# A fused mLSTM, soft-MoE and Sinkhorn-MoE kernel: another order of the early loads, and the first placed rows in halves

## Chip, cores and metric

One core of one Trainium2 chip, one launch. The metric is the device time of the whole program in microseconds. Every time below is of that core.

## What is computed

Three stages feed each other. The first is a gated recurrence over 768 steps for 4 batches of 8 heads with head dimension 40, the second a soft mixture of 8 experts over the 3072 resulting rows of 320, the third a Sinkhorn-balanced mixture of 8 experts:

```python
for t in range(S):                       # S = 768
    m_new = np.maximum(f_gate[:, :, t] + m, i_gate[:, :, t])
    f_stab = np.exp(f_gate[:, :, t] + m - m_new)
    i_stab = np.exp(i_gate[:, :, t] - m_new)
    C = f_stab[:, :, None, None] * C + i_stab[:, :, None, None] * np.einsum('bhd,bhe->bhde', vt, kt)
    n = f_stab[:, :, None] * n + i_stab[:, :, None] * kt
    h_tilde = np.einsum('bhde,bhe->bhd', C, qt)
    denom = np.maximum(np.abs(nq), 1.0)  # nq = n . qt
    o = 1.0 / (1.0 + np.exp(-o_gate[:, :, t]))
    y[:, :, t] = o * h_tilde / denom
# x: [3072, 320]. Soft MoE: slots = softmax(x @ phi) by column, relu(slots @ w1[e]) @ w2[e], combined by row.
# Main MoE: P = exp(x @ w_gate - max), 8 rounds of row and column scaling;
#           out = sum over e of P[:, e] * (relu(x @ w1[e]) @ w2[e])
```

## The kernel before, in words

The program is raw: each engine has its own instruction stream, and semaphores written out by hand order them. It has three parts, `attention_*`, `middle_*` and `experts_*`, one function for each engine.

The attention part works on 24 groups. A chunk is 128 time steps (6 of them, `NC`), a group is one batch in one chunk, and group i is batch i % 4 in chunk i // 4. Queries and keys of a group (lines 257, two loads, 320 KB) and keys and values in natural layout (line 263, one load, 372 KB) go to one of four slots (`SLOTS`). In `attention_pe` the round of iteration i spreads the decay exponents of group i + 2 (line 540), makes the scores of group i + 1 (line 553), then for group i takes what comes across from the state (line 597), what comes from within the chunk (line 607), the chunk's share of the state (line 627), turns an x tile (line 568) and turns the group's sums back (line 615). ScalarE takes the exponentials (line 434) and opens the output gates in place in x (lines 398, 400); GpSimd masks them (line 327), weighs the values (line 341) and multiplies the opened gates into the result (line 360); VectorE weighs the scores (line 826), scales, sums and normalizes (lines 847 to 882). The scores of group i + 1 wait until VectorE has weighed group i.

The input and forget gates are scanned along time by VectorE in three ranges of chunks, `PHASES = ((0, 1), (1, 3), (3, NC))`. `gates_scan` of range 0 comes first, range 1 in iteration 0, and range 2 in steps over iterations 3 to 8: its first scan, `scan_max(2)` (line 723, 384 columns), stands in iteration 3 behind the weighing of group 4. A range is loaded by `load_gate` (line 241): for each of the two gates four loads, one for a batch, whose source repeats the eight heads four times (`KINDS`) by a broadcast dimension that comes first. SyncE loads the forget gate's ranges between its other loads, ScalarE issues all three ranges of the input gate, twelve loads, before it does anything else. `cum_of[0]`, the rows of range 0 placed by head, is made by one VectorE instruction (line 816), for which TensorE's first spread waits (line 534).

SyncE issues every other load of this part in the order of `attention_sp`. Before the loop: gates, groups 0 to 3, the output gates of chunk 0 (`load_o`, line 249) and the last gate range. In the loop, iteration i waits until group i's slot is free (lines 289, 291), loads group i + 4, and then the rest: output gates of chunks 1 and 2 at i = 0 and of chunks 3 to 5 at i = 3, `phi` and `w_gate` at i = 2, and in every iteration one of the 24 pieces of the soft MoE's first layer `s_w1` (line 306). `middle_sp` then loads the second layer `s_w2` (line 1006), the main layers' `m_w1` and the first two `m_w2` (`raw`, lines 1033, 1040), which GpSimd splits (lines 1058, 1060) before TensorE's main loop. That loop (lines 952 to 964) fills the rest of the program.

```python
for i in range(NG):
    if i + SLOTS < NG:
        sp.wait_ge(sem("within_done"), i + 1)
        if i < NCS:
            sp.wait_ge(sem("share_ready"), i + 1)
        load_queries(i + SLOTS)
        load_values(i + SLOTS)
```

Of the kernel before, what the change touches and what calls it, by code (L numbers as in the profile page):

```python
# [6 lines left out]
ALU = mybir.AluOpType  # L7
ACT = mybir.ActivationFunctionType
F32 = mybir.dt.float32
# [3 lines left out]
P = 128  # L13
# [4 lines left out]
T = 128  # L18
# [23 lines left out]
def pipeline(nc, gates, qk_t, nat, o_nat, phi, s_w1, s_w2, w_gate, m_w1, m_w2, out):  # L42
# [200 lines left out]
    def attention_sp(sp):  # L243
        load_gate(sp, 0, 0)

        def load_o(phase):

            lo, hi = PHASES[phase]
            sp.dma_start(x[:, :, :].rearrange("p (b c) d -> p b (c d)", c=NC)[:, :, lo * DM:hi * DM],
                         o_nat[:, :, lo:hi, :].rearrange("b p c d -> p b (c d)")).then_inc(sem(f"o_in{phase}"), 16)  # L250
# [26 lines left out]
        load_gate(sp, 0, 2)  # L277
        load_values(3)

# [7 lines left out]
# [4 lines that stand above are left out]
                    sp.wait_ge(sem("share_ready"), i + 1)  # L291
                load_queries(i + SLOTS)
                load_values(i + SLOTS)
            if i == 0:
                load_o(1)
            if i == 2:
                load_gate_weights()
            if i == 3:
                load_o(2)
            e, k = i // NK, i % NK  # L300
            k0, ks = KCH[k]
            if e == NE // 2 and k == 0:
                sp.wait_ge(sem("rows_split"), 6)
                sp.wait_ge(sem("cols_turned"), 2)
            dst = s_w1_t[e // 2][:, 2 * (e % 2) + k, :] if k < 2 else s_w1_t[e // 2][LOW * (e % 2):LOW * (e % 2) + ks, 4, :]
            sp.dma_start(dst, s_w1[e, k0:k0 + ks, :]).then_inc(sem("s_w1_early"), 16)
# [86 lines left out]
    def attention_act(act):  # L393
        def open_gate(i):

            act.wait_ge(sem(f"o_in{over_phases(i // B)}"), 16)
# [83 lines left out]
        for phase in range(len(PHASES)):  # L480
            load_gate(act, 1, phase)
# [45 lines left out]
    def attention_pe(pe):  # L527

        def spread(i):
# [3 lines left out]
            if i == 0:  # L533
                pe.wait_ge(sem("cum_placed0"), 1)
            elif i % B == 0:
                pe.wait_ge(sem("cum_placed"), c)
            for a in range(2):
                if i >= 1:
# [152 lines left out]
    def attention_dve(dve):  # L691
# [108 lines left out]
        def gates_scan(p):  # L800
# [15 lines left out]
        dve.tensor_tensor(cum_of[0][:, :, :], m_rows[:, 0:T].bitcast(F32).unsqueeze(1).to_broadcast([P, H, T]),  # L816
                          head_mask[:, :].unsqueeze(2).to_broadcast([P, H, T]), ALU.mult).then_inc(sem("cum_placed0"), 1)
# [806 lines left out]
```

## Time and profile before

| what | before |
|---|---|
| median of 3 timed runs | 986.59 us (985.78 to 986.62) |
| the profiled execution's own time | 983.16 us |
| its span | 981.5 us |
| TensorE busy | 963.6 us, 98% of the span |
| VectorE busy | 521.7 us, 53% |
| ScalarE busy | 350.5 us, 36% |
| GpSimd busy | 175.6 us, 18% |
| DMA | 71.97 MB, mean 73 GB/s |

Engines: PE is TensorE (PEld its weight load), DVE VectorE, ACT ScalarE, POOL GpSimd, SP SyncE; a q behind a name is that engine's queue of DMA issues. L553 is line 553 of the kernel. "PEclk" is the granted TensorE clock as a share of full speed. In a timeline each row begins with start and duration in us and may end with the idle time of the engine ahead of it and what ended that. Times are counted from the span's start.

### The profile page before, as it was taken

How to read it: one execution, taken by the hardware profiler on the slowest of the kernel's cores; microseconds unless marked ns; L12 is line 12 of the kernel's file. 1: busy time of each engine (PE TensorE's matmuls, PEld its weight loads, DVE VectorE, ACT ScalarE, POOL GpSimd, SP SyncE). 2: the span in 40 equal slices, each digit the busy share in tenths (PEclk: the TensorE clock that was granted, in tenths of full speed). 3: DMA queues.
4: the chain of work that ended last, by engine and by line, in shares of the span. 5: the costliest groups of instructions: out<-in, count | busy, mean ns of one | idle time of the engine just before them, and what ended most of it. 6: DMA issues, size and time to landing. Idle time of an engine off the chain costs nothing.

```text
span 981.5 us, 19463 instructions
## 1 busy us (share of the span) xinstructions
PE 963.6 (98%) x7347; PEld 904.8 (92%) x7347; DVE 521.7 (53%) x1067; ACT 350.5 (36%) x753; POOL 175.6 (18%) x162
## 2 busy tenths in 40 slices
PE   8899999999999999999999999999999999999998
PEld 4678876588999999999999999999999999999997
DVE  6699866155564444545444444444444444444544
ACT  4566651232333333333333333333333333333332
POOL 4578742302023100210030003000300030000000
PEclk9899999999999999999999999999999999999999
DMA  6887779980002000200020002000200010000111
GB/s 190 244 264 228 228 230 371 307 251 1 1 1 75 2 0 0 76 1 0 1 75 0 0 0 75 0 0 0 75 0 0 10 64 0 0 0 22 40 40 61
DMA packets 23967, 71.97 MB, mean 73 GB/s; under 512 B 3632, under 2 KB 7984, under 8 KB 21872
## 3 DMA queue, kind: packets, MB, share of 16 engines
q1 hardware_dynamic: 23488, 70.94, 23.0%
q8 instruction: 31, 0.51, 0.2%
q10 hardware_dynamic: 432, 0.39, 0.2%
q14 instruction: 16, 0.13, 0.0%
HBM read 63.72 MB, written 3.93 MB: 69 GB/s over the span
## 4 chain that ended last, share of the span: by engine, by line
PE 93%; DMA 4%; SPq 1%; DVE 1%; POOL 0%; issue 0%; ACT 0%; DVEq 0%; POOLq 0%
PE bank L964 23%; PE bank L962 23%; PE bank L963 23%; PE bank L952 9%; DMA qk<-in_qk_t 4%; PE bank L553 2%; PE bank L607 2%; PE bank L597 2%; PE bank L1215 1%; PE bank L615 1%; PE bank L1175 1%; PE bank L1194 1%; PE bank L525 1%; PE bank L568 1%; PE bank L540 1%; PE bank L1205 1%
## 5 line engine op out<-in xcount | busy, mean ns | idle before, releaser
L976 DVE SCALAR_TENSOR_TENSOR h_lo<-bank,h_hi 128x384 fp32r<-128x384 f32 x512 | 285.5, 558 | 365.9 <-ACT h_hi L971 365.6
L963 PE MATMUL bank<-w_lo,h_hi 128*128 128x320 f32 x1536 | 474.7, 309 | 0.0
L964 PE MATMUL bank<-w_hi,h_lo 128*128 128x320 f32 x1536 | 474.1, 309 | 0.0
L962 PE MATMUL bank<-w_hi,h_hi 128*128 128x320 f32 x1536 | 474.1, 309 | 0.0
L971 ACT ACTIVATE h_hi<-bank 128x384 fp32r<-128x384 f32 x512 | 251.3, 491 | 509.5 <-PE bank L952 509.5
L962 PEld LDWEIGHTS bank<-w_hi,h_hi 128*128 128x128 f32 x1536 | 288.8, 188 | 0.0
L964 PEld LDWEIGHTS bank<-w_hi,h_lo 128*128 128x128 f32 x1536 | 288.3, 188 | 0.0
L963 PEld LDWEIGHTS bank<-w_lo,h_hi 128*128 128x128 f32 x1536 | 288.3, 188 | 0.0
L952 PE MATMUL bank<-cT,a_buf 128*128 (+1 forms) x512 | 174.1, 340 | 0.0
L952 PEld LDWEIGHTS bank<-cT,a_buf 128*128 128x128 f32 x512 | 96.3, 188 | 3.9 <-issue 3.8
L1482 POOL CAST w_hi<-raw 128x2560 fp32r<-128x2560 f32 x6 | 13.9, 2322 | 452.5 <-DMA raw<-in_m_w 452.5
L1504 DVE SCALAR_TENSOR_TENSOR acc<-bank,prob,acc 128x320 f32 (+1 forms) x171 | 92.5, 542 | 2.9 <-PE bank L964 2.9
L327 POOL TENSOR_SCALAR_AFFINE_SELECT decay<-decay 128x512 f32<-128x512 f32 x48 | 33.0, 710 | 33.2 <-ACT decay L434 33.2
L553 PEld LDWEIGHTS bank<-qk 40*128 40x128 f32 x384 | 24.1, 193 | 14.3 <-DMA qk<-in_qk_t 7.7
L826 DVE TENSOR_TENSOR wts<-bank,decay 128x512 f32<-128x512 f32 x48 | 30.7, 680 | 7.6 <-PE bank L553 7.6
L1484 POOL TENSOR_TENSOR w_lo<-raw,w_hi 128x2560 fp32r<-128x2560 f32 x6 | 34.5, 5756 | 0.5
L553 PE MATMUL bank<-qk 40*128 40x128 f32 x384 | 28.8, 291 | 5.8 <-DMA qk<-in_qk_t 5.8
L434 ACT ACTIVATE decay<-bank 128x512 f32<-128x512 f32 x48 | 26.0, 594 | 10.9 <-POOL vw L341 7.1
L607 PE MATMUL bank<-wts,nat 128*64 128x128 f32 x384 | 27.1, 285 | 0.0
L525 PE MATMUL bank<-ones 128*128 128x256 f32 (+1 forms) x64 | 24.7, 516 | 1.1 <-POOL ones L309 1.1
L607 PEld LDWEIGHTS bank<-wts,nat 128*64 128x64 f32 x384 | 21.2, 140 | 4.7 <-DVE wts L826 1.5
L441 ACT ACTIVATE vT<-bank 128x512 f32<-128x512 f32 x24 | 14.3, 596 | 30.7 <-PE bank L607 30.6
(181 smaller groups left out, 544.2 us busy)
## 6 DMA issues: line engine op xcount, KB each, us to landing
s_w<-in_s_w SPq DMA_DIRECT2D x8, 1280.0 KB, 7.3
raw<-in_m_w SPq DMA_DIRECT2D x8, 1280.0 KB, 5.7
nat<-in_nat SPq DMA_DIRECT2D x24, 372.0 KB, 7.2
s_w<-in_s_w SPq DMA_DIRECT2D x16, 512.0 KB, 8.2
m_w<-in_m_w SPq DMA_DIRECT2D x8, 1024.0 KB, 15.1
qk<-in_qk_t SPq DMA_DIRECT2D x48, 160.0 KB
out<-acc SPq DMA_DIRECT2D x8, 480.0 KB, 2.8
s_w<-in_s_w SPq DMA_DIRECT2D x8, 256.0 KB, 8.0
```

The lines of the kernel that those rows point to most:

```text
L327: pool.affine_select(out=decay[i % 2][:, a, :, :], in_=decay[i % 2][:, a, :, :], compare_op=ALU.is_ge, fill=0.0, base=0, pattern=[[0, PAIR ...
L525: pe.matmul(dst[:, 0:blocks * P], ones[:, :], ones[:, :].unsqueeze(1).to_broadcast([P, blocks, P]), start=True, stop=True)
L553: last = pe.matmul(ps_qk[a][:, n, :], now[rows, 1, n, :], now[rows, 0, n, :], start=True, stop=True)
L607: last = pe.matmul(ps_vT[LOW * a:LOW * a + LOW, n, :], nt[i % SLOTS][:, end - LOW:end], wts[i % 2][:, a, n, :], start=True, stop=True)
L952: pe.matmul(bank[6 + j % 2][:, 0:TB], a_buf[par][:, j * P:(j + 1) * P], cT[:, bass.ds(tb * TB, TB)], start=True, stop=True).then_inc(sem(" ...
L962: pe.matmul(dst, h_hi[j % HBUF][:, cols], w2_hi[par][:, j, :], start=j == 0, stop=False)
L963: pe.matmul(dst, h_hi[j % HBUF][:, cols], w2_lo[par][:, j, :], start=False, stop=False)
L964: last = pe.matmul(dst, h_lo[j % HBUF][:, cols], w2_hi[par][:, j, :], start=False, stop=j == FJ - 1)
L971: act.activation(h_hi[j % HBUF][:, :], bank[6 + j % 2][:, 0:TB], ACT.Relu).then_inc(sem("hi_done"), 1)
L976: dve.scalar_tensor_tensor(h_lo[j % HBUF][:, :], bank[6 + j % 2][:, 0:TB], 0.0, h_hi[j % HBUF][:, :].bitcast(F32), ALU.max, ALU.subtract). ...
L1484: pool.tensor_tensor(w2_lo[nxt][:, :, :], raw[nxt][:, :, :], w2_hi[nxt][:, :, :].bitcast(F32), ALU.subtract)\
L1504: dve.scalar_tensor_tensor(dst, bank[TPB * bank_par + ti][:, 0:DM], prob_flat[:, bass.ds(g * (NE + 1) + e, 1)], dst, ALU.mult, ALU.add).th ...
```

## The change

The output gates are loaded one chunk at a time, chunk 0 where it was and the others in iterations 2, 5, 9, 13 and 17. The pieces of `s_w1` begin in iteration 4 instead of 0, one an iteration, and two an iteration in the last four. Both gates' last range is loaded by SyncE, in iteration 1 behind the loads of group 5; ScalarE issues only ranges 0 and 1. The first placed rows are made in two halves by head, and TensorE's first two spread matmuls wait for one half each.

```diff
--- before.py
+++ after.py
@@ -243,11 +243,10 @@
     def attention_sp(sp):
         load_gate(sp, 0, 0)
 
-        def load_o(phase):
-
-            lo, hi = PHASES[phase]
-            sp.dma_start(x[:, :, :].rearrange("p (b c) d -> p b (c d)", c=NC)[:, :, lo * DM:hi * DM],
-                         o_nat[:, :, lo:hi, :].rearrange("b p c d -> p b (c d)")).then_inc(sem(f"o_in{phase}"), 16)
+        def load_o(c):
+
+            sp.dma_start(x[:, :, :].rearrange("p (b c) d -> p b c d", c=NC)[:, :, c, :],
+                         o_nat[:, :, c, :].rearrange("b p d -> p b d")).then_inc(sem(f"o_in{c}"), 16)
 
         def load_queries(i):
 
@@ -274,8 +273,17 @@
         load_values(2)
         load_o(0)
         load_queries(3)
-        load_gate(sp, 0, 2)
         load_values(3)
+
+        def load_first_layer(piece):
+
+            e, k = piece // NK, piece % NK
+            k0, ks = KCH[k]
+            if e == NE // 2 and k == 0:
+                sp.wait_ge(sem("rows_split"), 6)
+                sp.wait_ge(sem("cols_turned"), 2)
+            dst = s_w1_t[e // 2][:, 2 * (e % 2) + k, :] if k < 2 else s_w1_t[e // 2][LOW * (e % 2):LOW * (e % 2) + ks, 4, :]
+            sp.dma_start(dst, s_w1[e, k0:k0 + ks, :]).then_inc(sem("s_w1_early"), 16)
 
         def load_gate_weights():
 
@@ -291,19 +299,18 @@
                     sp.wait_ge(sem("share_ready"), i + 1)
                 load_queries(i + SLOTS)
                 load_values(i + SLOTS)
-            if i == 0:
-                load_o(1)
+            if i == 1:
+                for j in range(2):
+                    load_gate(sp, j, 2)
             if i == 2:
                 load_gate_weights()
-            if i == 3:
-                load_o(2)
-            e, k = i // NK, i % NK
-            k0, ks = KCH[k]
-            if e == NE // 2 and k == 0:
-                sp.wait_ge(sem("rows_split"), 6)
-                sp.wait_ge(sem("cols_turned"), 2)
-            dst = s_w1_t[e // 2][:, 2 * (e % 2) + k, :] if k < 2 else s_w1_t[e // 2][LOW * (e % 2):LOW * (e % 2) + ks, 4, :]
-            sp.dma_start(dst, s_w1[e, k0:k0 + ks, :]).then_inc(sem("s_w1_early"), 16)
+                load_o(1)
+            if i >= 5 and i % B == 1 and i // B + 1 < NC:
+                load_o(i // B + 1)
+            if i >= B:
+                load_first_layer(i - B)
+            if i >= NG - B:
+                load_first_layer(i)
 
     def attention_pool(pool):
         pool.memset(ones[:, :], 1.0).then_inc(sem("ones_ready"), 1)
@@ -393,7 +400,7 @@
     def attention_act(act):
         def open_gate(i):
 
-            act.wait_ge(sem(f"o_in{over_phases(i // B)}"), 16)
+            act.wait_ge(sem(f"o_in{i // B}"), 16)
             o = x[:, tile_of(i), :]
             act.activation(o, o, ACT.Tanh, scale=0.5).then_inc(sem("gate_tanh"), 1)
             act.wait_ge(sem("gate_tanh"), i + 1)
@@ -477,7 +484,7 @@
             act.activation(eal[:, lo - 1:lo + 1, :], src[:, n * P:n * P + BH].rearrange("p (c h) -> p c h", h=BH // 2), ACT.Exp)\
                .then_inc(sem("eal_ready"), 1)
 
-        for phase in range(len(PHASES)):
+        for phase in range(2):
             load_gate(act, 1, phase)
         pick_batch(0)
         pick_batch(1)
@@ -530,12 +537,12 @@
 
             c = i // B
             pe.wait_ge(sem("batch_picked"), i + 1)
-            if i == 0:
-                pe.wait_ge(sem("cum_placed0"), 1)
-            elif i % B == 0:
+            if i > 0 and i % B == 0:
                 pe.wait_ge(sem("cum_placed"), c)
             for a in range(2):
-                if i >= 1:
+                if i == 0:
+                    pe.wait_ge(sem("cum_placed0"), a + 1)
+                else:
                     pe.wait_ge(sem("exp_ready"), 2 * (i - 1) + a + 1)
                 pe.matmul(ps_cum[a], a_one[i % 2][:, :], cum_of[c % 2][:, a * PAIRS:(a + 1) * PAIRS, :],
                           start=True, stop=True).then_inc(sem("cum_spread"), 1)
@@ -813,8 +820,10 @@
         rows_of_biases(0)
         dve.wait_ge(sem("rows_split"), 2)
         dve.wait_ge(sem("head_masked"), 1)
-        dve.tensor_tensor(cum_of[0][:, :, :], m_rows[:, 0:T].bitcast(F32).unsqueeze(1).to_broadcast([P, H, T]),
-                          head_mask[:, :].unsqueeze(2).to_broadcast([P, H, T]), ALU.mult).then_inc(sem("cum_placed0"), 1)
+        for a in range(2):
+            half = slice(a * PAIRS, (a + 1) * PAIRS)
+            dve.tensor_tensor(cum_of[0][:, half, :], m_rows[:, 0:T].bitcast(F32).unsqueeze(1).to_broadcast([P, PAIRS, T]),
+                              head_mask[:, half].unsqueeze(2).to_broadcast([P, PAIRS, T]), ALU.mult).then_inc(sem("cum_placed0"), 1)
 
         def weigh(i):
```

## Rows read from the trace of the kernel before

**Rows 1.** Windows: us; busy us (instructions) of PE, PEld, DVE, ACT, POOL; PEclk, DMA share, GB/s

```profile
41.36:49.01 7.65, 7.65 (x66) 6.66 (x66) 3.74 (x8) 2.10 (x7) 1.75 (x4) 0.62 0.95 252
43.53:65.96 22.43, 20.13 (x260) 16.90 (x260) 19.48 (x42) 12.57 (x32) 13.19 (x17) 0.92 0.94 277
49.01:53.99 4.98, 4.98 (x66) 4.19 (x65) 4.83 (x11) 3.22 (x10) 3.39 (x5) 1.00 1.05 370
49.01:66.11 17.10, 14.65 (x212) 12.22 (x212) 15.89 (x35) 11.05 (x29) 13.09 (x17) 1.00 0.92 277
62.10:152.50 90.40, 87.48 (x1130) 71.85 (x1126) 72.36 (x175) 55.62 (x139) 60.46 (x77) 1.00 0.78 233
198.50:981.50 783.00, 778.18 (x5233) 768.73 (x5231) 388.75 (x765) 252.68 (x515) 67.05 (x20) 1.00 0.08 26
```

**Rows 2.** Timeline of TensorE, 0 to 42 us

```profile
1.07 9.64 PE L525 MATMUL bank<-ones 128*128 128x512 f32 x16 [1.07 <-POOL ones L309]
11.53 0.69 PE L540 MATMUL bank<-cum_of,a_one 128*128 128x512 f32 x2 [0.83 <-ACT a_one L452]
...
21.51 1.16 PE L553 MATMUL bank<-qk 40*128 40x128 f32 x16 [1.10 <-DMA qk<-in_qk_t]
...
27.30 1.16 PE L553 MATMUL bank<-qk 40*128 40x128 f32 x16 [1.19 <-DMA qk<-in_qk_t]
...
41.36 2.08 PE L553 MATMUL bank<-qk 40*128 40x128 f32 x16 [2.90 <-DMA qk<-in_qk_t]
```

**Rows 3.** Timeline of SyncE, the issues of 11 to 28 us

```profile
11.46 0.35 SPq L263 DMA_DIRECT2D nat<-in_nat  x1
...
13.60 4.68 SPq L241 DMA_DIRECT2D gate<-in_gates  x4
18.32 0.45 SPq L263 DMA_DIRECT2D nat<-in_nat  x1
...
20.27 0.35 SPq L263 DMA_DIRECT2D nat<-in_nat  x1
20.67 0.43 SPq L249 DMA_DIRECT2D x<-in_o_nat  x1
...
27.17 0.35 SPq L263 DMA_DIRECT2D nat<-in_nat  x1
```

**Rows 4.** DMA issues, a window for each of those loads: KB, us to landing

```profile
nat<-in_nat SPq DMA_DIRECT2D x1, 372.0 KB, 11.0
...
nat<-in_nat SPq DMA_DIRECT2D x1, 372.0 KB, 12.8
...
nat<-in_nat SPq DMA_DIRECT2D x1, 372.0 KB, 14.1
...
x<-in_o_nat SPq DMA_DIRECT2D x1, 1280.0 KB, 18.0
...
nat<-in_nat SPq DMA_DIRECT2D x1, 372.0 KB, 16.0
```

**Rows 5.** Timeline of ScalarE, its first issues

```profile
0.81 8.84 ACTq L241 DMA_DIRECT2D gate<-in_gates  x12
```

**Rows 6.** Timeline of VectorE: placed rows, the range of 384 columns, normalizing

```profile
9.83 1.23 DVE L816 TENSOR_TENSOR cum_of<-m_rows,head_mask 128x1024 fp32r<-128x1024 f32 x1
...
36.03 2.29 DVE L723 TENSOR_TENSOR_SCAN gate<-gate,gate,gate 128x384 f32<-128x384 f32 x1
...
39.63 0.77 DVE L882 TENSOR_TENSOR scaled_num<-numden,absden 128x320 f32<-128x320 f32 x1
...
58.14 1.21 DVE L753 TENSOR_TENSOR_SCAN gate<-gate,gate 128x384 f32<-128x384 f32 x1
```

**Rows 7.** Timeline of GpSimd, then of TensorE: the first main w2

```profile
187.42 5.60 POOL L1060 TENSOR_TENSOR w_lo<-raw,w_hi 128x2560 fp32r<-128x2560 f32 x1
...
198.38 0.31 PE L962 MATMUL bank<-w_hi,h_hi 128*128 128x320 f32 x1
```

**Rows 8.** Timeline of TensorE, 66 us

```profile
66.11 0.52 PE L568 MATMUL bank<-ident,x 128*128 128x128 f32 x3 [1.07 <-DVE logit L833]
```

## The prediction

> **What bounds the kernel now.** I read the windows first. From 198.5 us to the end TensorE is busy 778 of 783 us at full clock while the DMA engines are 0.08 busy, and from 62.1 to 152.5 it is busy 87.5 of 90.4 [rows 1]. Nothing in the change shortens TensorE's work there, so whatever it wins or loses lies ahead of 62 us and is carried to the end by TensorE's program order. I call the start of the score matmuls (line 553) of group i T(i). In the early stretch TensorE waits at T(2), T(3) and T(5) for the queries' load: 1.1, 1.2 and 2.9 us [rows 2]. The round that begins with T(5), 41.36 to 49.01, runs at a mean granted clock of 0.62, down to 1.2 GHz in part; the round takes 7.65 us where group 6's, with the same 66 matmuls at full clock, takes 4.98 [rows 1]. So the loads, not the arithmetic, set T(5).
>
> The queue's price list comes from issue plus time to landing [rows 3, 4]. Values of group 2 land at 11.46 + 11.0 = 22.5, of group 3 at 31.1, of group 4 at 34.4, the output gates of chunks 1 and 2 at 38.7, values of group 5 at 43.2. The landings follow the order of issue. One group's queries and values cost 34.4 - 31.1 = 3.3 us; two output-gate chunks 4.3, so one 2.15; between the values of groups 2 and 3 lie one chunk, a group and the four SyncE gate loads of the last range: 8.6 - 2.15 - 3.3 leaves 3.1 us for these four. Between 38.7 and 43.2 a group and a piece of s_w1: 1.2 for the piece.
>
> **The change part by part.**
>
> *ScalarE issues four gate loads fewer.* Its twelve took 8.84 us [rows 5], so four are 2.9. Its first real work, picking batch 0, stood behind the issues and a table load, and TensorE waited 0.83 us for it [rows 2], though its rows stood at 9.8, where VectorE goes on to the placed sums [rows 6]. With the issues ending 2.9 us sooner, picking starts with its rows at 9.9. The placed sums took 1.23 us in one piece, from 9.83 [rows 6]; the first of two halves (0.65 us) frees TensorE's first spread at 10.5, and the second follows 0.65 later, beside the first matmul. TensorE's filler ends at 10.7 and becomes the limit: the spread that began at 11.53 [rows 2] starts at 10.75. Gain 0.8 us. The added wait and the added VectorE instruction cost nothing there: what is queued behind them on VectorE, weighing group 0, waits for score matmuls that stand behind the spread anyway.
>
> *The queue before T(5).* ScalarE's four loads leave (3.1 us, taken from the SyncE four, which are alike), so values of group 2 land at 19.4. SyncE's four leave too, chunks 1 and 2 and the first piece of s_w1. Chunk 0: 21.6; group 3: 24.9; group 4: 28.2; group 5: 31.5, as against 43.2. The queries land about 1 us ahead of their values. Then T(2) = 20.4 (the old 21.51 less its wait) - 0.8 = 19.6, with queries there at 18.4. T(3) is 4.6 us of TensorE work later, at 24.2; queries 3 come at 23.9, and VectorE, whose first scan no longer waits for the second gate range but is nearly full, allows 24.4. I take 24.4, against 27.30. From 27.30 TensorE had 11.1 us of work without a wait, to 38.46 where the idle time ahead of 41.36 begins [rows 2], so T(5) = 35.5, queries 5 long there. T(6) could be 5.0 later, 40.5.
>
> *The last gate range goes behind group 5's loads, all eight of its loads on SyncE.* Here the change adds a wait. SyncE passes group 1's share at about 23.1 and issues queries and values to 25, then the eight gate loads; at 1.17 us each (4.68 for four, [rows 3]) that is until 34.4, and group 6's loads, the gate weights and chunk 1 stand behind them on SyncE, which the queue covers. They land after 31.5: the eight cost 2 x 3.1 = 6.2, so 37.7. VectorE comes to their scan (line 723) right behind weighing group 4. That was at 36.03 [rows 6], and is 2.9 earlier now, 33.1. It waits 4.6 us. Queued behind this wait are the normalizing of group 3, the weighing of group 5 (for which T(6) waits), and behind the first GpSimd's group 3 output. The scan of this width took 2.29 beside a GpSimd operation, while the other scan of that width took 1.21 [rows 6]; I take 1.2, as GpSimd will have gone idle. Normalizing came right behind it: from the scan's end, 38.3, to 40.4, where its last instruction ends [rows 6], is 2.1; a little of that was a wait, so 1.9. Weighing group 5 starts at 37.7 + 1.2 + 1.9 = 40.8 and T(6) = 42.1, against 49.01.
>
> *VectorE then sets the pace.* From weighing group 5 (43.53) to the kept logits (65.96) it was busy 19.5 of 22.4 us [rows 1]. Without its gaps it ends at 40.8 + 19.5 = 60.3; TensorE turned an x just after this, at 66.11, having waited 1.07 us for it [rows 8]. Now it does so at 60.4: 5.7 us earlier. TensorE alone would be there sooner: between T(6), 49.01, and 66.11 it was busy 14.65 us [rows 1], so 42.1 + 14.65 = 56.8. If the clock falls again in the 1.6 us idle ahead of T(6), the round costs 7.65 for 4.98 and this is 59.4: still hidden behind VectorE. Queries 6 and 7 land at about 40 and 46 (37.7 + 3.3, then weights, a chunk and 3.3), inside T(6) and T(7) near 47.1.
>
> *Output gates by chunk, from group 2's, 5's, 9's, 13's and 17's loads on.* Same bytes, 2.15 us each; chunk 1 lands at about 44, and is wanted when ScalarE opens group 4's gates at about 46. From 62.1 to 152.5 the DMA engines are 0.78 busy [rows 1]: 20 us spare, against 6.5 for the three chunks of that stretch. Nothing, or with no cover 2 us each.
>
> *s_w1.* The four pieces that leave the start pay there (counted). At the end nine pieces instead of five stand behind group 23: 4 x 1.2 to 1.7 = 5 to 7 us more queue, but 5.7 us earlier. What stands behind is second- and main-layer weights. The tightest is the split of the first main w2: done at 193.0, wanted at 198.4 [rows 7], 5.4 us of slack, with every issue before it earlier too. I cost it at nothing.
>
> Sum: -5.7 us. The profiled execution took 983.16 (span 981.5), so 977.5; the median of the timed runs is 986.59, which gives 980.9.
>
> Why would eight small loads, 384 KB, cost 6 us? The four SyncE loads are 192 KB for 3.1 us, where 2.15 us moved 640 KB [rows 3, 4]: the rows say they use few engines. The rule behind it: the Trainium skill, DMA: Bandwidth & Descriptors, in the section on why a DMA increments its semaphore by 16, says that an access pattern's slowest dimension sets how many engines a load gets, up to 16. The gate loads' source begins with a dimension of 4 (KINDS), so four engines. The trace agrees with 3.1 us where an even spread at 252 GB/s [rows 1] would take 0.8.
>
> **Bounds.** The eight gate loads, 384 KB, at the 252 GB/s of the stretch from 41.36 [rows 1]: 1.6 us, landing 33.1. At SyncE's issue pace, 9.4: landing 40.9, and 1.1 more if the scan takes 2.3. I take 6.2, because it is the same load in the same queue.
>
> **The rivals.**
> 1. *No new wait.* The gates land by 34. Then VectorE scans at 33.1 to 34, weighs group 5 by 37.1, and the turned x of 66.11 comes at 55.8 to 56.7 (TensorE alone: 40.5 + 14.65 = 55.2): a gain of about 9.7 us, 976.9. For it: the engines are not all equally loaded and the eight may overtake. Against: the price list. Chance 0.15.
> 2. *Smaller gain.* The eight at issue pace: 1.5 to 2.5 us, 984.6; or VectorE's early work keeps T(3) late. Chance 0.15.
> 3. *Slower: the last gate range lands too late.* One mechanism: it decides at a landing of 43.4 (no gain); from 45.4 on it is slower by 2. At 1.8 us each, over twice the list's price, the eight end at 45.9, VectorE weighs group 5 at 49.0 and TensorE, idle from 40.5, turns the x at 68.6: slower by 2.5, 989.1. Against: SyncE's own pace of 1.17 us bounds what was seen. Chance 0.07.
> 4. *The change does not reach the end.* The s_w1 pieces moved behind group 23 delay the w2 split by their full 5 to 7 us with no gap to take them up: the gain is eaten at 198 us, 986. Chance 0.08.
> The forecast has 0.55.
>
> **How the numbers follow.** 0.2% is 2 us, about what a measurement of this kernel can tell from none. Faster by more: forecast and rival 1, most of rival 2: 0.79. Same: 0.13 (rival 4, the rest of 2). Slower: 0.08. Range: from just inside the earliest bound (rival 1), 977.0, to the latest, 985.1: landing 40.9 and a slow scan leave 1.4 us of gain.
>
> **What would show it.** T(2) near 19.6, T(3) 24.4, T(5) 35.5 without a wait for queries. VectorE's line 723 of 384 columns waiting some 4 to 5 us for the gate loads and starting near 37.7; T(6) near 42 released by VectorE; the x behind the kept logits turned near 60.4. No wait in the windows from 150 to 200 us. It is wrong if line 723 does not wait, if T(5) still waits for queries, or if an early gain at 60 us is gone at 198 us.

## The result and the profile after

| what | before | after |
|---|---|---|
| median of the timed runs | 986.6 us (985.78 to 986.62) | 976.6 us (974.82 to 978.3) |
| ratio after to before, 95% interval | | 0.9902 (0.988 to 0.9925) |
| the profiled execution's own time | 983.16 us | 976.47 us |
| its span | 981.5 us | 974.8 us |
| TensorE busy | 963.6 us, 98% | 962.1 us, 99% |

One more timed execution of before, 3309.73 us, is not counted in its median; nothing on record says why it was so long. The change made the kernel faster by 10.0 us, 1.0%. The forecast was 5.7 us, 980.9; the time lies 0.4 us below the low end of the range, 977.0. The two profiled executions differ by 6.7 us.

TensorE's timeline after, where it answers to [rows 2, 8] (start, duration, and at the end the idle time ahead and what ended it; L560 is the old L553):

```profile
10.05 1.01 PE L547 MATMUL bank<-cum_of,a_one 128*128 128x512 f32 x2
...
19.19 1.16 PE L560 MATMUL bank<-qk 40*128 40x128 f32 x16
...
24.15 1.16 PE L560 MATMUL bank<-qk 40*128 40x128 f32 x16 [0.36 <-DVE wts L835]
...
35.25 1.16 PE L560 MATMUL bank<-qk 40*128 40x128 f32 x16
...
40.24 1.16 PE L560 MATMUL bank<-qk 40*128 40x128 f32 x16
...
57.77 0.52 PE L575 MATMUL bank<-ident,x 128*128 128x128 f32 x3 [1.71 <-DVE logit L842]
```

The three waits for the queries' load are gone. Score matmuls start at T(2) = 19.19 (21.51 before), T(3) = 24.15 (27.30), T(5) = 35.25 (41.36) and T(6) = 40.24 (49.01). The only wait ahead of a score matmul that is shown up to T(6) is 0.36 us for VectorE's weights, and the turned x waits for the kept logits, as before.

VectorE's timeline after: the placed rows in halves and the last range's first scan [rows 6].

```profile
9.21 1.29 DVE L825 TENSOR_TENSOR cum_of<-m_rows,head_mask 128x512 fp32r<-128x512 f32 x2
...
34.04 1.12 DVE L730 TENSOR_TENSOR_SCAN gate<-gate,gate,gate 128x384 f32<-128x384 f32 x1 [1.07 <-DMA gate<-in_gates]
...
37.18 1.28 DVE L835 TENSOR_TENSOR wts<-bank,decay 128x512 f32<-128x512 f32 x2
```

SyncE's issues around the eight gate loads, then a window on each of two loads of values and on chunk 1's output gates (KB, us to landing):

```profile
18.56 0.35 SPq L262 DMA_DIRECT2D nat<-in_nat  x1
...
23.53 0.35 SPq L262 DMA_DIRECT2D nat<-in_nat  x1
23.93 5.30 SPq L241 DMA_DIRECT2D gate<-in_gates  x8
...
33.64 0.59 SPq L248 DMA_DIRECT2D x<-in_o_nat  x1
```

```profile
nat<-in_nat SPq DMA_DIRECT2D x1, 372.0 KB, 10.7
...
nat<-in_nat SPq DMA_DIRECT2D x1, 372.0 KB, 5.4
...
x<-in_o_nat SPq DMA_DIRECT2D x1, 640.0 KB, 5.2
```

The values of group 3, issued at 12.62, land at 12.62 + 10.7 = 23.3; those of group 5 at 23.53 + 5.4 = 28.9, where they landed at 43.2 before [rows 3, 4]. The queue's backlog went from 16.0 us for that load to 5.4. SyncE passed the eight gate loads in 5.30 us, 0.66 each. The scan that needs them starts at 34.04, so they landed 5.1 us behind group 5's values. While they drain, the 16 DMA engines are only 0.25 busy, which is what four of them fully busy would give:

```profile
27.50:28.50 1.00, 1.00 (x17) 0.81 (x11) 1.00 (x3) 0.87 (x2) 0.09 (x1) 1.00 0.25 94
```

Windows of the trace after (us, busy us and instructions of PE, PEld, DVE, ACT, POOL, then PEclk, DMA share, GB/s):

```profile
37.18:57.62 20.44, 17.72 (x255) 14.57 (x254) 19.39 (x43) 14.58 (x38) 16.55 (x21) 1.00 0.85 244
58.00:149.70 91.70, 89.59 (x1124) 72.58 (x1122) 70.29 (x171) 53.50 (x135) 58.90 (x78) 1.00 0.89 261
190.60:193.20 2.60, 2.60 (x12) 2.47 (x12) 0.64 (x2) 0.49 (x1) 0.00 (x0) 0.55 1.07 361
193.20:974.80 781.60, 776.78 (x5223) 767.40 (x5221) 388.48 (x763) 252.25 (x514) 67.09 (x20) 1.00 0.08 26
```

Against windows of the trace before over the same work:

```profile
66.30:158.00 91.70, 89.59 (x1124) 72.63 (x1122) 69.67 (x171) 53.99 (x137) 59.13 (x78) 1.00 0.79 246
...
198.38:199.90 1.52, 1.52 (x12) 1.46 (x12) 0.83 (x2) 0.49 (x1) 0.00 (x0) 1.00 1.12 329
199.90:981.50 781.60, 776.78 (x5223) 767.39 (x5221) 388.04 (x763) 252.19 (x514) 67.05 (x20) 1.00 0.08 26
```

Here one can count where the 6.7 us come from. The turned x stands 66.11 - 57.77 = 8.34 us earlier; TensorE's busy time in the 91.7 us behind it is the same to the hundredth. The main loop starts at 190.61 instead of 198.38, 7.8 earlier, and its first twelve matmuls take 2.60 us instead of 1.52: the granted clock is 0.55 there, the end of a stretch at 1.2 GHz that began near 189.5. From there to the end both take 781.60 us. So the early part gave 8.3, and a stretch of 3.4 us at half clock that this execution had and the other had not took back 1.7.

### The profile page after: what moved, and what is told of

Read it like the earlier page. It is cut to its first block, busy times and chain, and to the rows that moved or that the text cites. A ratio compares the mean times of both kernels' runs of the same rounds, so it can differ in the third digit from the quotient of the medians.

```text
span 974.8 us, 19467 instructions
## 1 busy us (share of the span) xinstructions
PE 962.1 (99%) x7347; PEld 903.8 (93%) x7347; DVE 521.6 (54%) x1068; ACT 350.8 (36%) x753; POOL 176.2 (18%) x162
## 4 chain that ended last, share of the span: by engine, by line
PE 94%; DVE 3%; ACT 1%; issue 1%; ACTq 0%; POOL 0%; DMA 0%; DVEq 0%; POOLq 0%
PE bank L973 23%; PE bank L971 23%; PE bank L972 23%; PE bank L961 9%; PE bank L560 2%; PE bank L614 2%; PE bank L604 2%; PE bank L622 1%; PE bank L1224 1%; PE bank L547 1%; PE bank L1184 1%; PE bank L1203 1%; PE bank L532 1%; PE bank L575 1%; PE bank L1214 1%
## 5 line engine op out<-in xcount | busy, mean ns | idle before, releaser
L560 PEld LDWEIGHTS bank<-qk 40*128 40x128 f32 x384 | 23.3, 187 | 8.5 <-issue 8.5
L560 PE MATMUL bank<-qk 40*128 40x128 f32 x384 | 27.9, 285 | 0.4 <-DVE wts L835 0.4
L614 PEld LDWEIGHTS bank<-wts,nat 128*64 128x64 f32 x384 | 20.5, 136 | 4.6 <-DVE wts L835 1.5
L367 POOL TENSOR_TENSOR x<-scaled_num,x 128x320 f32<-128x320 f32 x24 | 21.8, 910 | 13.3 <-DVE scaled_num L891 11.3
```

The lines of the kernel that those rows point to most:

```text
L560: last = pe.matmul(ps_qk[a][:, n, :], now[rows, 1, n, :], now[rows, 0, n, :], start=True, stop=True)
L614: last = pe.matmul(ps_vT[LOW * a:LOW * a + LOW, n, :], nt[i % SLOTS][:, end - LOW:end], wts[i % 2][:, a, n, :], start=True, stop=True)
```

## The experiments

Each kernel was timed in several rounds beside the kernel before on the same chip; in the four groups of runs the median of before was 986.9, 985.9, 986.7 and 986.2 us. Each group ran on another chip, so between groups the ratios are to be compared, not the times.

**The kernel before, again.** No edit.

> The kernel before, unchanged, profiled a second time, because its profiled execution (983.2 us) was 3.4 us faster than the median of its timed ones (986.6). Theory 1 (the missing 3 to 4 us of the gain are TensorE clock): this profile again has the idle ahead of T(5) and a stretch at 1.2 GHz behind it, and a second such stretch, of some 5 to 7 us, that the first profile did not have; its own time is near 986.6. Theory 2 (the gap is in what lies around the profiled span, or chance): one low stretch of 6.8 us as before, own time near 983.2, and a median that scatters by 3 us.

985.31 us, ratio 0.9981 (0.9958 to 1.0005). More slow stretches than one were there, as theory 1 had it, but this profiled execution is also slower than the median. It is another sort than the first: own time 990.16. Windows of its two slow rounds and of the stretch where the main loop begins, then TensorE's waits:

```profile
38.67:46.70 8.03, 8.03 (x67) 7.15 (x67) 3.78 (x8) 2.84 (x8) 3.08 (x6) 0.57 0.94 254
60.02:67.90 7.88, 7.88 (x66) 7.05 (x67) 3.87 (x11) 2.46 (x6) 2.82 (x4) 0.59 0.60 157
199.00:250.00 51.00, 47.99 (x314) 39.54 (x314) 28.79 (x59) 13.16 (x28) 8.05 (x2) 0.93 0.36 102
```

```profile
38.67 1.67 PE L553 MATMUL bank<-qk 40*128 40x128 f32 x16 [2.37 <-DMA qk<-in_qk_t]
...
60.02 2.08 PE L553 MATMUL bank<-qk 40*128 40x128 f32 x16 [1.50 <-DMA qk<-in_qk_t]
...
226.75 4.48 PE L1215 MATMUL bank<-m_w,soT 128*32 128x512 f32 x24 [3.01 <-DVE acc L1371]
```

The queue went faster at first: T(2) and T(3) do not wait for queries here, and T(5) is at 38.67, not 41.36. T(8) waits 1.50 us, where the first profile has, in TensorE's timeline of before,

```profile
61.44 1.16 PE L553 MATMUL bank<-qk 40*128 40x128 f32 x16 [0.57 <-DMA qk<-in_qk_t]
```

So T(8) was bound by the queries' load in both executions. In b_again a round behind each of the two waits runs at a granted clock of 0.57 to 0.59 and takes 8 us instead of 5. Later the same stretch of 51 us holds 314 matmuls where the first profile had 358. The kernel before thus has its waits for queries, and its stretches at half clock, not in the same places in each execution: the first profile has four such waits, 5.8 us in all, and one slow stretch of 6.8 us; this one has two, 3.9 us, and four slow stretches, 20.5 us.

**One part alone, on the kernel before.** p_o loads the output gates by chunk with the new schedule; p_gates moves the last gate range behind group 5's loads; p_sw1 starts the pieces of `s_w1` in iteration 4, two an iteration at the end. The edits, shortened:

```diff
 p_o:      +if i == 2: load_o(1)    +if i in (5, 9, 13, 17): load_o(i // B + 1)
 p_gates:  +if i == 1: load_gate(sp, 0, 2); load_gate(sp, 1, 2)
           ScalarE: -for phase in range(3)  +for phase in range(2)
 p_sw1:    +if i >= B: load_first_layer(i - B)
           +if i >= NG - B: load_first_layer(i)
```

> The kernel before with the output gates loaded chunk by chunk at the places of the change, nothing else. Theory 1 (queue ahead of T(5)): the 4.3 us of chunks 1 and 2 leave, queries 5 land near 37, T(5) starts at 38.5 straight behind TensorE's work, no idle, so no low clock in its round: 2.9 + 2.7 = 5.5 us faster, 981. Rival (the gates and not the output gates hold the queue): T(5) stays above 40 and the gain is under 2 us, 985.

> The kernel before with only the last gate range moved, all eight loads on SyncE behind group 5's loads. Theory 1: T(2) and T(3) come about 2.5 us earlier, queries 5 land near 36 to 37; but the eight loads stand behind chunks 1 and 2 and two pieces of s_w1 and land at 42 or later, VectorE's line 723 waits for them for 8 us, and most of the early gain is lost: 984 to 986. Rival (moving the gates is what the gain comes from): 979 to 981.

> The kernel before with only the s_w1 pieces moved (from iteration 4 on, two in each of the last four). Theory 1: one piece of 1.2 us less ahead of T(5), which starts at 40.1 instead of 41.36: 985.3 if the clock still falls in the idle time of 1.6 us, 982.7 if it does not. Rival (the end of the part pays for it, nine pieces behind group 23): 986.6 or slower, with a wait at the first main w2 split.

| kernel | median us | ratio (95%) | T(5) | T(6) | kept logits |
|---|---|---|---|---|---|
| p_o | 980.45 | 0.9944 (0.9916 to 0.9971) | 36.7 | 41.7 | 59.6 |
| p_gates | 982.62 | 0.9945 (0.9924 to 0.9965) | 35.5 | 45.1 | 64.9 |
| p_sw1 | 977.72 | 0.9888 (0.9857 to 0.9918) | 39.7 | 46.3 | 63.3 |

"Kept logits" is where VectorE has copied them, 65.96 in the first profile of before. p_o alone gives 6.5 us, p_gates 4.3 and the `s_w1` pieces alone 9.2, about the whole gain: the parts overlap and do not add. For p_o that is what was expected; p_gates is 1.4 us better than its range, and p_sw1 5 us better than the theory and 9 better than the rival, so both missed it. The profiles of p_gates and p_sw1 are each the slowest of their runs (987.6 and 988.5), so the last three columns stand for slow executions of these two. In p_gates the price of the moved gates shows, VectorE first and TensorE behind it:

```profile
40.32 1.02 DVE L729 TENSOR_TENSOR_SCAN gate<-gate,gate,gate 128x384 f32<-128x384 f32 x1 [7.07 <-DMA gate<-in_gates]
```

```profile
45.12 2.08 PE L559 MATMUL bank<-qk 40*128 40x128 f32 x16 [4.55 <-DMA qk<-in_qk_t]
```

With the old loads still ahead of them the gates come 7 us late, and the queries of group 6, behind them in the queue, 4.6 us.

**p_sw1 again**, since one profiled run of it (988.5) stood far from its other four (976.5 to 982.5).

> The kernel before with only the s_w1 pieces moved, again: its five runs lay at 976.5 to 977.7 (clock 0.999 to 1.000) and at 982.5 and 988.5. Theory 1 (shorter idle time at T(5) often avoids the low clock): a profile at clock 0.999 has T(5) near 39 with an idle time under 2 us, a full-clock round behind it and T(9) near 62; the median is 977 to 981. Theory 2 (the first runs were chance): 983 to 985 with the low stretch behind T(5).

978.17 us (977.74 to 978.81), ratio 0.9908 (0.9885 to 0.9932), as theory 1 expected. TensorE's timeline, then the landing of group 5's values, issued at 24.54:

```profile
37.00 1.16 PE L560 MATMUL bank<-qk 40*128 40x128 f32 x16 [0.71 <-DMA qk<-in_qk_t]
41.98 1.16 PE L560 MATMUL bank<-qk 40*128 40x128 f32 x16
```

```profile
nat<-in_nat SPq DMA_DIRECT2D x1, 372.0 KB, 13.7
```

They land at 38.2, against 40.2 in b_again and 43.2 in the first profile. SyncE issued them at the same time as in b_again, 24.5, so it is the queue that got shorter and not SyncE that got there sooner. T(5) still waits 0.71 us, but its round runs at full clock, and nothing later waits for queries: kept logits at 58.9. The move of `s_w1` is nearly enough by itself: the kernel after, timed on the same chip in the same rounds, took 978.24 us (ratio 0.9913, below), which cannot be told from it.

**One part undone, on the kernel after.** Each is the reverse of its edit above (u_o, u_gates, u_sw1). g_late issues the eight gate loads one iteration later:

```diff
-            if i == 1:
+            if i == 2:
                 for j in range(2):
                     load_gate(sp, j, 2)
```

> The kernel after with the last gate range put back where it was (SyncE's four loads ahead of group 3's values, ScalarE's four in its twelve first issues); the rest of the change stays. Theory 1 (queue): T(2) and T(3) come 1 to 2 us later than after (20.4 to 21.5 and 25.5), T(5) near 36.5, and line 730 does not wait; since VectorE sets the pace from there, 976.5 to 978. Rival (the move of the gates carries the gain): 981 or more.

> The kernel after with the output gates put back (chunks 1 and 2 together in iteration 0, 3 to 5 in iteration 3). Theory 1: 4.0 us more in the queue ahead of group 5 and of the gates, T(5) unchanged near 35.3, but the gates land near 38, VectorE waits 5 us for them in line 723's place, T(6) near 42: 4 us slower than after, 980.6. Rival (TensorE alone sets the pace, VectorE's wait is hidden): 977.

> The kernel after with the s_w1 pieces put back to one an iteration from 0 on. Theory 1: 1.3 us more in the queue ahead of the gates, VectorE waits 2.4 us instead of 1.1: 0.5 to 1.3 us slower than after, 977 to 978; the stretch behind 150 us is no better, as it had no wait. Rival (the four pieces at the end cost something after): faster than after, 975.

> The kernel after with the eight loads of the last gate range one iteration later, behind group 6's loads. It prices the lateness alone. Theory 1 (VectorE sets the pace): they land near 37 instead of 34, VectorE waits 4 us instead of 1.1, and the x behind the kept logits turns some 2 to 3 us later: 979 to 980. Rival (slack on TensorE takes it up): 976.5 to 977.

| kernel | median us | ratio (95%) | scan's wait, start | T(6), wait | kept logits |
|---|---|---|---|---|---|
| after | 976.61 | 0.9902 (0.988 to 0.9925) | 1.07, 34.04 | 40.2, none | 57.6 |
| u_gates | 978.9 | 0.9929 (0.9909 to 0.9949) | none, 33.9 | 41.2, none | 58.6 |
| u_o | 980.88 | 0.9954 (0.993 to 0.9979) | 6.67, 40.19 | 43.6, 2.76 | 63.6 |
| u_sw1 | 980.19 | 0.995 (0.9933 to 0.9967) | 3.32, 36.25 | 40.8, 0.55 | 61.5 |
| g_late | 980.42 | 0.9947 (0.993 to 0.9964) | 4.46, 37.36 | 42.0, 1.75 | 62.0 |

The kernel after stands in this table with its first runs, from another chip. The interval of u_gates overlaps with its own, and its profile was its slowest run (986.0; the other four 975.8 to 979.3), with a wait of 1.47 us for queries at 130.7 and one of 1.77 us for the main layers' weights at 186.4 that the kernel after does not have. u_gates falls between its theory and its rival, u_o met its theory, u_sw1 is 2 to 3 us slower than expected and g_late 0.4.

The gates came late wherever more stood ahead of them, and that is my forecast's new wait, in p_gates and in three neighbours of the change. What it costs is not its length. In u_sw1 T(6) is 0.56 us later than in the kernel after and the kept logits 3.9. TensorE's timeline and the window of the round of T(6), then the same round after:

```profile
40.80 1.16 PE L557 MATMUL bank<-qk 40*128 40x128 f32 x16 [0.55 <-DVE wts L832]
43.70 1.64 PE L601 MATMUL bank<-state,qk 104*128 104x123 f32 x6 [1.73 <-DVE numden L862]
```

```profile
40.80:50.30 9.50, 7.76 (x65) 6.96 (x65) 7.52 (x17) 3.25 (x8) 3.46 (x6) 0.64 0.86 251
```

```profile
40.24:45.70 5.46, 5.10 (x68) 4.24 (x67) 5.26 (x14) 3.28 (x10) 3.78 (x5) 1.00 0.88 251
```

65 matmuls busy for 7.76 us at a granted clock of 0.64, where 68 took 5.10 at full clock. Idle time of 0.55 and 1.73 us was followed by 6.8 us at 1.2 GHz. u_o, g_late and p_gates show such a stretch at the same place, of 6.8, 6.8 and 10.2 us. So a wait here costs its own length and then 2.6 to 3.3 us more (g_late, u_o, u_sw1: what the kept logits are late beyond what T(6) is late).

**Is it the clock at T(5) alone?** b_fill puts three filler matmuls, whose results nothing uses, ahead of the scores of group 5, so that TensorE is not idle while it waits.

```diff
+            if i == 4:
+                pe.wait_ge(sem("sums_read"), i)
+                keep_busy(pe, 2, bank[4])
+                keep_busy(pe, 1, bank[4], 2)
             if i + 1 < NG:
                 scores(i + 1)
```

> The kernel before with filler matmuls (2.7 us, results unused) ahead of the scores of group 5, where TensorE idles 2.9 us for the queries. Nothing else moves, T(5) stays at 38.7 to 41.4. Theory 1 (idle time ahead of T(5) brings the stretch at 1.2 GHz): the round behind T(5) runs at full clock in 5.0 us, 2 to 3 us faster than before, 983.5 to 984.5, and the mean granted clock of the runs rises by 0.003. Theory 2 (the low clock comes whatever TensorE does there): no change, 986.5.

986.49 us, ratio 1.0002 (0.9984 to 1.002): nothing. T(5) is at 39.96 with 0.30 us of wait, T(6) at 45.99 with 0.97, and their rounds and T(7)'s run at full clock. Then, in TensorE's timeline and in the window behind it:

```profile
50.98 1.16 PE L553 MATMUL bank<-qk 40*128 40x128 f32 x16
...
62.51 2.08 PE L553 MATMUL bank<-qk 40*128 40x128 f32 x16 [4.67 <-DMA qk<-in_qk_t]
```

```profile
58.00:71.00 13.00, 8.49 (x66) 7.65 (x66) 5.07 (x14) 4.42 (x10) 3.75 (x5) 0.61 0.63 155
```

The wait is at T(8) now and brought the half clock with it. T(8) is at 62.5 here, at 61.4 and 60.0 in the two profiles of before: group 8's queries land about then whatever TensorE does at T(5). The theory "the clock behind T(5) is the cost" falls, and the measured time is its rival's for another reason than the rival gave: the clock did stay up behind T(5), but the loads are late again three groups on.

**Is it chunks 3 to 5 ahead of T(8)?** In the kernel before these 1920 KB are issued in iteration 3. b_o3 moves them to iteration 5, b_fill_o3 does so on top of b_fill.

```diff
-            if i == 3:
+            if i == 5:
                 load_o(2)
```

> The same move without the filler. Theory 1: the low clock behind T(5) stays, T(8) comes at 59 to 61 without a wait for queries, and the second low stretch that the second profile of before had at 59.6 goes with the idle time: 983 to 985. Rival (the filler alone explains b_fill_o3): no gain, 986.5.

> The filler of b_fill, and the load of the output gates of chunks 3 to 5 moved from iteration 3 to iteration 5, behind the queries of groups 8 and 9. b_fill kept the clock up behind T(5) and won nothing, and its profile shows T(8) waiting 4.7 us for queries 8. Theory 1 (in the kernel before, the queue binds at T(8) and not only at T(5), so time won between them is given back there): with 5.9 us less ahead of queries 8, T(8) comes near 57 to 58 without a wait and the run takes 981 to 983. Rival (something later gives it back): 986.

985.08 us, ratio 0.9992 (0.9974 to 1.001), and 985.09 us, ratio 0.9985 (0.9968 to 1.0002): neither can be told from before, and the 981 to 983 expected of b_fill_o3 missed. T(8) comes without a wait in both, and the x behind the kept logits at 64.5 and 63.9, some 2 us sooner than in the first profile of before, which the timed runs do not show. In b_fill_o3 T(5) to T(9) come at full clock, T(6) after a wait of 1.01 us, and then TensorE's timeline has

```profile
65.22 1.16 PE L553 MATMUL bank<-qk 40*128 40x128 f32 x16
72.80 1.16 PE L553 MATMUL bank<-qk 40*128 40x128 f32 x16 [2.52 <-DMA qk<-in_qk_t]
```

The wait is at T(10) now, with 3.4 us at half clock behind it: the lateness of the queue was passed on a second time.

**The kernel after, again.**

> The kernel after, unchanged, with more timed runs and a second profile. Theory 1 (the gain over the forecast is low-clock time that the change removes): the runs' mean granted clock is 0.997 to 1.000 against 0.992 for before, the median 976 to 977.5, and a run's time follows its clock. Theory 2 (chance of four runs): the median moves to 979 or more and the clock to 0.995.

978.24 us (976.29 to 982.01), ratio 0.9913 (0.9886 to 0.994): the median lies between the two theories, the clocks, 0.996 to 1.000, are those of the first. In its profile the scan waits 1.84 us instead of 1.07. T(6) = 40.2 as in the first, but behind it TensorE waits for VectorE longer, 1.29 us where it was 0.36:

```profile
42.67 1.30 PE L604 MATMUL bank<-state,qk 104*128 104x123 f32 x8 [1.29 <-DVE numden L865]
```

A stretch of 3.4 us at 1.2 GHz follows, T(7) is 48.0 instead of 45.65 and the kept logits 59.6. Gates 0.8 us later cost 2 us here: the kernel after stands close to the edge.

**Does the scan's wait cost anything in the kernel after?** g16_last lays out the last gate range on the host for all 128 rows, so that two loads bring it instead of eight.

```diff
+        if phase == 2:
+            eng.dma_start(dst[:, lo:hi], gates[j, :, lo:hi]).then_inc(sem(f"gates_in{phase}"), 16)
+            return
```

> The kernel after with the last gate range laid out on the host for all 128 rows and loaded by two loads of 128 rows instead of eight of 32; bytes into the chip's memory are the same. Theory 1 (eight loads on four engines cost 5 us): the scan of the last range finds its data, no wait in line 730's place, and group 6's loads land 3 to 4 us sooner; since VectorE waited only 1.1 us, 0.5 to 1 us faster than after. Rival (few engines cost nothing, the bytes do): the scan still waits for them at 33 to 34 us.

976.77 us (974.91 to 979.02), ratio 0.99 (0.9878 to 0.9922). SyncE's issues, a window on the second of the two loads, VectorE and TensorE:

```profile
23.96 1.03 SPq L240 DMA_DIRECT2D gate<-in_gates  x2
```

```profile
gate<-in_gates SPq DMA_DIRECT2D x1, 192.0 KB, 5.6
```

```profile
32.91 2.28 DVE L733 TENSOR_TENSOR_SCAN gate<-gate,gate,gate 128x384 f32<-128x384 f32 x1
```

```profile
57.78 0.41 PE L578 MATMUL bank<-ident,x 128*128 128x128 f32 x2 [1.71 <-DVE logit L845]
```

No wait, and in the profile nothing gained: the scan starts 1.1 us earlier, but takes 2.28 instead of 1.12, so it ends at 35.2 in both. GpSimd works beside it in either, from 32.5 to 34.4 on placing rows and from 34.3 on masking; only the scan that runs beside the first is slow. Kept logits at 57.6, as after. Beside the kernel after on the same chip (978.24) it is 1.5 us faster in the median, with intervals that overlap. It tells the price of small loads: the second of the two, issued at 24.43, landed at 24.43 + 5.6 = 30.0, 1.2 us behind group 5's values (28.8), where the eight took 5.1 us.

**The halves.** u_halves makes the first placed rows in one piece again.

> The kernel after with the first placed rows made in one piece. Theory 1: TensorE's first spread starts 0.4 to 0.5 us later (10.5 instead of 10.05) and all else follows, 0.4 us slower than after, not to be told from it in the timed runs (977 to 978.5). Rival (0 or the scan sets T(3) anyway): T(3) stays at 24.1.

977.31 us, ratio 0.9912 (0.9888 to 0.9936). First spread at 10.65 and T(0) at 11.3 instead of 11.0, kept logits at 57.9: 0.3 us, too little for the timed runs to tell.

**A version beyond the change.** best lays out all gate ranges on the host for 128 rows, one load for each gate and range; VectorE copies the kept logits before `shift_bias(2)` and `last_columns(2)`, and ScalarE opens group 6's gates behind its copy of turned values.

```diff
+        eng.dma_start(dst[:, lo:hi], gates[j, :, lo:hi]).then_inc(sem(f"gates_in{phase}"), 16)
...
+            if i >= 7 and i % B == 3:
+                keep_logits((i - 7) // B)
             if i == 7:
                 shift_bias(2)
                 last_columns(2)
```

> The kernel after with the gates of all three ranges laid out for 128 rows (one load for a gate and range instead of four), the kept logits of chunk 1 ahead of the last range's biases on VectorE, and one output gate opened behind the turned values. Theory 1: the first scan starts up to 2 us earlier but the filler holds TensorE's first spread at 10; the waits of 1.7 and 0.8 us ahead of T(9) and T(8) shrink to under 0.8 in all: 1.5 to 2.5 us faster than after, 974.5 to 975.5. Rival (VectorE sets the pace, so what leaves one place comes back at the next weighing): 976.5.

974.65 us (973.89 to 978.85), ratio 0.9889 (0.9864 to 0.9915), under both runs of the kernel after (976.6 and 978.2) by 2 to 3.6 us. TensorE's timeline:

```profile
55.25 0.52 PE L575 MATMUL bank<-ident,x 128*128 128x128 f32 x3 [0.33 <-DVE logit L842]
```

The wait for the kept logits is 0.33 instead of 1.71 and the x is turned 2.5 us sooner. The intervals of its ratio and of the kernel after's overlap, so the timed runs alone do not show a gain; the step at 55 us is plain in the trace. Which of its three edits made it was not tried.

## Why the prediction was right and wrong

**The loads set T(5).** Right, and measured nearly to the number: T(2) 19.2 for 19.6, T(3) 24.15 for 24.4, T(5) 35.25 for 35.5, no wait for queries. The first spread came at 10.05, not 10.75; it was worth little (u_halves).

**The price list.** This step failed in size, on the cautious side. Group 5's values landed at 28.9, not 31.5. In the kernel after the loads of groups 4 and 5 followed each other by 26.2 (18.56 and 7.7 us, in the trace) to 28.9, 2.7 us a group where I took 3.3. The eight gate loads cost 5.1 us, not 6.2, and SyncE issued each in 0.66 us, not 1.17. All my prices came from one execution, and b_again shows that its queue was a slow one: there T(5) is at 38.7 and not 41.4 in the same kernel, and group 4's values land 3.0 us behind group 3's, not 3.3. The two errors together made the gates 3.7 us early: 34.0, not 37.7. The reason given for the price holds. The Trainium skill, DMA: Bandwidth & Descriptors, in the section on why a DMA increments its semaphore by 16, has the access pattern's slowest dimension set the number of engines. The traces agree: the engines are 0.25 busy while the eight loads drain, whose pattern begins with 4, and they take 5.1 us; the same 384 KB over 128 rows took 1.2 (g16_last).

**The new wait.** Its place and kind were right: line 730 does wait for the gates. It waits 1.07 us (1.84 in the second profile), not 4.6. By g16_last the wait of 1.07 us costs nothing; the one of 1.84 did (after_again). The scan took 1.12 us, near my 1.2, but by luck: I had it short because GpSimd would be idle, and GpSimd was masking from 34.3 on. So what happened in the early stretch is nearly rival 1, "no new wait", to which I gave 0.15: gates by 34, x turned at 57.8, where rival 1 had 55.8 to 56.7 and the forecast 60.4. The sum's term for the early part should have been 8.3 us, not 5.7.

**VectorE then sets the pace.** Right, but for its gaps. From weighing group 5 at 37.18 it was busy 19.4 of 20.4 us; I took 19.5 and put the gaps at nothing, and they were 1.0 us. The remaining wait of 1.71 us for the logits is VectorE's, and best, which only reorders VectorE and ScalarE and loads the gates otherwise, shortens it.

**The half clock behind a wait.** I took the half clock behind a wait as something hidden by VectorE. u_sw1, u_o and g_late say otherwise: with a wait of 0.55 to 2.8 us ahead of T(6), the kept logits come 4 to 6 us later, since VectorE and TensorE wait for each other in a slow round: from weighing group 5 to the kept logits VectorE waited 1.9 us for TensorE in g_late, 0.5 in the kernel after. g_late is nearly the kernel that I forecast: scan at 37.4 (forecast 37.7), T(6) at 41.98 (42.1). But TensorE's timeline there has the x behind the kept logits at 62.1, forecast 60.4:

```profile
41.98 1.61 PE L559 MATMUL bank<-qk 40*128 40x128 f32 x16 [1.75 <-DVE wts L834]
...
62.11 0.52 PE L574 MATMUL bank<-ident,x 128*128 128x128 f32 x3 [1.71 <-DVE logit L841]
```

With the waits that I expected, the slow round was not hidden behind VectorE. That g_late's median, 980.4 us, is near the forecast of 980.9 is luck: its x is 1.7 us later than forecast, and the base of the sum, next but one, was too high.

**The tail.** No wait showed from 150 us on, as forecast. The w2 split ended at 186.9, its user started at 190.6: 3.7 us of slack left of 5.4. That the nine pieces cost nothing was right in this execution, with less to spare; u_gates, which loads the pieces alike, has a wait of 1.77 us for the main layers' weights at 186.4.

**The base of the sum.** This step failed most. I took 3.4 us as a fixed distance between the profiled execution (983.16) and the median (986.6) and forecast both kernels with it. After, the distance is 0.1 us, and in b_again the profile lies 4.9 us above the median of the same kernel: the distance is the place of one execution among others. Of the 4.3 us between forecast and result this base is 3.3 and the early part 2.6; the 1.7 us lost at half clock near 190, which the forecast did not have, hid part of it. Had one looked at the profiled execution alone, 977.5 forecast and 976.5 measured, two errors would have nearly cancelled.

The mean granted clock of the whole execution says, as an estimate, where the 3.3 went. It was 0.995 in the profiled execution of before, 0.990 to 0.993 in 66 of the 86 timed ones of the experiments, and 0.996 to 1.000 after. If (1 - clock) times the span is the time lost to half clock, that is 4.9 us for 0.995, 7.9 for 0.992, 2.0 for 0.998: the medians differ by 5.9 us in it and the profiles by 2.9, and the 3.0 between is near the 3.3 by which the medians differ more than the profiles. The reckoning is rough. The mean also counts low clock behind TensorE's last matmul, where it costs nothing: in the first profile of before, the last 3.5 us have

```profile
978.00:981.50 3.50, 0.00 (x0) 0.00 (x0) 0.19 (x1) 0.00 (x0) 0.00 (x0) 0.63 0.40 140
```

which is 1.3 of its 4.9 us. And among the timed runs of before the 20 at 0.990 took 987.0 us in the mean and the 15 at 0.995 took 983.7, 3.3 us apart for 4.9 by the formula. That the change removed, in other executions, waits and slow stretches that my one trace did not show is thus argued from the clocks and from b_again, not shown run by run.

**Why the wait could not be cured one at a time.** "The loads set T(5)" was too narrow. In the kernel before each round of 5 us brings the queue a group (2.7 to 3.3 us) and a piece of `s_w1` (1.2), so a lateness made at the start is hardly made up. b_fill and b_fill_o3 show T(8) and then T(10) bound as well, and neither they nor b_o3 gain anything that the timed runs can tell. What pays is taking bytes out of the first iterations: four pieces of `s_w1` are about 5 us of queue, and that alone gave 0.9888 and 0.9908. The other two parts alone give 0.9944 and 0.9945. They do not add to it in full. Undone in the kernel after, the output gates and the `s_w1` pieces still have some 4 us each, mostly by keeping a small wait from becoming a slow stretch; the 2.3 us of the gates' move are not clear of noise, and the trace of u_gates has the kept logits 1.0 us later.

**Left open.** How much of the whole gain each part has cannot be said more closely than this, since single executions of one kernel differ by more than the parts do. A stretch of 3.4 to 6.8 us at 1.2 GHz near 190 to 200 us is in 12 of the 18 profiles; in the first profile of before it is not, in b_again it is; TensorE was not idle ahead of it in the profile after. b_again also has one at 227 behind a wait of 3.0 us for VectorE. No experiment here touches these, and their part in the 3.3 us was only estimated. Nor was it tried why the same kernel lands group 5's values at 40.2 in one execution and at 43.2 in another.

## What to carry over

A load that is late because of a backlog is cured by taking bytes out of the queue ahead of it, not by covering the one wait; look for the pieces whose use is furthest off. Price a queue from more than one execution, and do not carry the distance between one profiled execution and the median over to another kernel; the mean clock of the timed runs, beside that of the profile, says whether the profile is a typical one. Where a wait is followed by a stretch at half clock, count both, and check whether a new wait of half a microsecond brings one.

## What the runs showed of the hardware that was not expected

- A wait of 0.55 us followed by one of 1.73 (u_sw1) stood ahead of 6.8 us at 1.2 GHz; 1.75 (g_late) and 2.76 us (u_o) ahead of the same, 1.29 us (after_again) ahead of 3.4. In the kernel after 0.80 us of idle time at 51 and 1.71 at 57.8 were followed by none.
- The same program's queue is not equally fast in each execution: T(5) at 41.4 and 38.7 in two of the kernel before, SyncE's four gate loads issued in 4.68 and in 2.65 us.
- Eight loads with a pattern that begins with 4 took 5.1 us of queue, with the DMA engines 0.25 busy from 27.5 to 28.5 us; two over 128 rows with the same bytes written took 1.2 us.
- The low clock also shows behind TensorE's last matmul (mean 0.63 in the last 3.5 us of the first profile of before), so the mean clock of an execution overstates what half clock cost it.
